# Weight pairs moved in parts of 1 MB, an earlier preparation of the last stage's second block, and two scatter waits changed

### What is the reference?

```python
def _moe_ref(x, w_gate, w_noise, noise, w1, w2):      # x: 2304 x 512, 8 experts of 512 x 1024 x 512
    logits = x @ w_gate
    noisy_logits = logits + np.log1p(np.exp(x @ w_noise)) * noise
    top2 = np.argpartition(-noisy_logits, 2, axis=1)[:, :2]
    top2_w = softmax(noisy_logits of top2)
    ...
    for e in range(E):
        for k in range(2):
            mask = top2[:, k] == e
            h = np.maximum(x[mask] @ w1[e], 0.0)
            out[mask] += top2_w[mask, k, None] * (h @ w2[e])

def _moe2_ref(x, w_in, w_out):                         # w_in 512 x 2048, w_out 2048 x 512
    h = x @ w_in
    g = h * np.cos(h)
    return g @ w_out

def reference(...):
    x = _attn_ref(q, k, v)      # causal products with a decay for each head, batch 4, 8 heads, 576 x 64
    x = _moe_ref(x, ...)
    return _moe2_ref(x, ...)
```

### What does the change do?

Three edits. (1) The first two pair loads are issued after ring chunks 3 and 5 of the front unit instead of after all chunks; each pair's store of 2 MB becomes two of 1 MB, and the three stores of a pair follow three successive ring loads instead of one. (2) In block 0 of the last layer, tiles of block 1 are weighted and transposed in slots 1 and 3 (three and two tiles) instead of slots 2 to 5, the copies, sums and splits follow earlier, and little is left for slot 7; the other blocks' splits and sums shift by a slot too; the first output rows of block 0 are copied out earlier within slot 8; product 2 takes bank 7 and no longer waits for `g_done`, for which tile 3's transpose waits. (3) Scatters of tiles 12 and 13 wait for products 1 and 3 instead of 2 and 3, those of tile 14 for none.

```diff
-PACED = {12: 2, 13: 3, 14: 4}
+PACED = {12: 1, 13: 3}
 ...
         def p_bank(i):
-            return ps[5 + i % 2]
+            return ps[7] if i == 2 else ps[5 + i % 2]
 ...
+            for f in range(2, FE):
+                load_chunk(RING + f, FE + f)
+                if f in (3, 5):
+                    load_pair(f // 2 - 1)
 ...
-            def store_pair(i):
+            def store_pair(i, piece):
                 sp.wait_ge(pair_lo, 3 * (i + 1))
-                sp.dma_start(w1_pairs[i], stage1[i % 2][:, :, :].bitcast(F32)).then_inc(pair_out[i % 2], 16)
-                sp.dma_start(w2_pairs[i], stage2[i % 2][:, :, :].bitcast(F32)).then_inc(pair_out[i % 2], 16)
-
-            for i in range(2):
-                load_pair(i)
+                if piece < 2:
+                    sp.dma_start(w1_pairs[i][:, piece, :], stage1[i % 2][:, piece, :].bitcast(F32)).then_inc(pair_out[i % 2], 16)
+                else:
+                    sp.dma_start(w2_pairs[i], stage2[i % 2][:, :, :].bitcast(F32)).then_inc(pair_out[i % 2], 16)
 ...
                     load_ring(g, f, e_next)
-                    if isinstance(g, int) and 1 < g <= PREP_UNITS + 1 and f == 1:
-                        next_pair(2 * (g - 1) - 1)
-                    if isinstance(g, int) and g <= PREP_UNITS and f == 5:
-                        next_pair(2 * (g - 1))
+                    if isinstance(g, int) and 1 < g <= PREP_UNITS + 1 and f in (1, 2, 3):
+                        store_pair(2 * g - 3, f - 1)
+                    if isinstance(g, int) and 1 < g <= PREP_UNITS and f == 1:
+                        load_pair(2 * g - 1)
+                    if isinstance(g, int) and g <= PREP_UNITS and f in (5, 6, 7):
+                        store_pair(2 * g - 2, f - 5)
+                    if isinstance(g, int) and g < PREP_UNITS and f == 5:
+                        load_pair(2 * g)
 ...
             def ahead(b, p):                                  # ScalarE
                 if b == 0:
+                    if p == 1:
+                        for j in range(3):
+                            prepare(first + j)
                     if p == 2:
-                        prepare(first)
-                        prepare(first + 1)
+                        for j in range(3):
+                            copy_raw(first + j)
                     if p == 3:
-                        copy_raw(first)
-                        copy_raw(first + 1)
-                        prepare(first + 2)
-                    if p == 4:
-                        copy_raw(first + 2)
                         prepare(first + 3)
-                    if p == 5:
-                        copy_raw(first + 3)
                         prepare(first + 4)
                         x2_high(1, 0)
                         x2_high(1, 1)
+                    if p == 4:
+                        copy_raw(first + 3)
+                        copy_raw(first + 4)
+                    if p == 5:
+                        x2_high(1, 2)
                     if p == 6:
-                        copy_raw(first + 4)
-                        x2_high(1, 2)
+                        for at in range(3, 6):
+                            x2_high(1, at)
                     if p == 7:
-                        for at in range(3, 7):
-                            x2_high(1, at)
+                        x2_high(1, 6)
 ...
             def ahead(b, p):                                  # VectorE
                 if b == 0:
-                    if p == 2:
-                        combine(first)
-                        combine(first + 1)
-                    if p in (3, 4, 5):
-                        combine(first + p - 1)
-                    if p == 5:
-                        x2_low(1, 0)
+                    if p == 1:
+                        for j in range(3):
+                            combine(first + j)
+                    if p == 3:
+                        combine(first + 3)
+                        combine(first + 4)
+                        x2_low(1, 0)
+                        x2_low(1, 1)
+                    if p == 4:
+                        x2_sum(1, 0)
+                        x2_sum(1, 1)
+                    if p == 5:
+                        x2_sum(1, 2)
+                        x2_sum(1, 3)
+                        x2_low(1, 2)
                     if p == 6:
-                        x2_low(1, 1)
-                        for i in range(4):
-                            x2_sum(1, i)
+                        for at in range(3, 6):
+                            x2_low(1, at)
                     if p == 7:
-                        for at in range(2, 7):
-                            x2_low(1, at)
+                        x2_low(1, 6)
 ...
             def transpose_x2(n):                              # TensorE
                 pe.wait_ge(x2_done, n + 1)
+                if n == 3:
+                    pe.wait_ge(g_done, 3)
 ...
-                above(pe, g_done, i - 1)
+                if i != 2:
+                    above(pe, g_done, i - 1)
 ...
                     if b == 0:
-                        if p == 2:
-                            transpose_x2(first)
-                            transpose_x2(first + 1)
-                        if p in (3, 4, 5):
-                            transpose_x2(first + p - 1)
+                        if p == 1:
+                            for j in range(3):
+                                transpose_x2(first + j)
+                        if p == 3:
+                            transpose_x2(first + 3)
+                            transpose_x2(first + 4)
```

More of the change, by code:

```diff
@@ L556, in _ @@
                 load_rows(j, 1)
[L557 to L560, removed]
             def load_pair(i):
@@ L565, in load_pair @@
                 sp.dma_start(raw_pair[i % 2][:, :], pairs[i]).then_inc(pair_in[i % 2], 16)
-            def store_pair(i):
+            for f in range(2, FE):
+                load_chunk(RING + f, FE + f)
+                if f in (3, 5):
+                    load_pair(f // 2 - 1)
+            for j in range(FRONT[1], TPU):
+                zero_block((E - 1) * TPU + j)
+            def store_pair(i, piece):
                 sp.wait_ge(pair_lo, 3 * (i + 1))
-                sp.dma_start(w1_pairs[i], stage1[i % 2][:, :, :].bitcast(F32)).then_inc(pair_out[i % 2], 16)
-                sp.dma_start(w2_pairs[i], stage2[i % 2][:, :, :].bitcast(F32)).then_inc(pair_out[i % 2], 16)
-            for i in range(2):
-                load_pair(i)
+                if piece < 2:
+                    sp.dma_start(w1_pairs[i][:, piece, :], stage1[i % 2][:, piece, :].bitcast(F32)).then_inc(pair_out[i % 2], 16)
+                else:
+                    sp.dma_start(w2_pairs[i], stage2[i % 2][:, :, :].bitcast(F32)).then_inc(pair_out[i % 2], 16)
             for j in range(TPU):
                 store_rows(0, j)
[L577 to L580, removed]
             def unit_loads(g):
@@ L623, in _ @@
             for i in range(2):
-                sp.wait_ge(pair_out[i], 32 * (FP // 2))
+                sp.wait_ge(pair_out[i], 48 * (FP // 2))
             load_w1(0)
@@ L843, in pair_high @@
                     if i >= 2:
-                        act.wait_ge(pair_out[i % 2], 32 * (i // 2))
+                        act.wait_ge(pair_out[i % 2], 48 * (i // 2))
                     nc.scalar.activation(stage1[i % 2][:, 0, 0:A_W], src[:, 0:A_W], ACT.Copy).then_inc(pair_hi, 1)
@@ L1002, in ahead @@
                     if p == 6:
-                        x2_high(b + 1, 2)
+                        for at in range(2, 5):
+                            x2_high(b + 1, at)
                     if p == 7:
-                        for at in range(3, 7):
-                            x2_high(b + 1, at)
+                        x2_high(b + 1, 5)
+                        x2_high(b + 1, 6)
             for slot in range(FP):
@@ L1041, in _ @@
                     ahead(b, p)
+                if p == 0 and b == 1:
+                    rows_out(0, 0)
                 turn(slot, 1)
@@ L1046, in _ @@
                 cosine(slot, 2)
-                if p == 0 and b == 1:
-                    rows_out(0, 0)
                 turn(slot, 3)
@@ L1479, in ahead @@
                     if p == 5:
-                        x2_sum(b + 1, 0)
-                        x2_sum(b + 1, 1)
+                        for i in range(4):
+                            x2_sum(b + 1, i)
                     if p == 6:
-                        x2_sum(b + 1, 2)
-                        x2_sum(b + 1, 3)
-                        x2_low(b + 1, 2)
+                        for at in range(2, 5):
+                            x2_low(b + 1, at)
                     if p == 7:
-                        for at in range(3, 7):
-                            x2_low(b + 1, at)
+                        x2_low(b + 1, 5)
+                        x2_low(b + 1, 6)
             for slot in range(FP):
@@ L1533, in _ @@
                 drain(slot, 5, h_sb[2], u3)
```

(4 more changed lines are left out.)

### What did one profiled run look like?

One profiled execution on the slowest core, in us unless ns is written; L12 is line 12 of the kernel. 1 busy time (PEld: TensorE's weight loads), 2 busy tenths in 40 slices (PEclk: granted clock), 3 DMA queues, 4 the chain that ended last, 5 costly groups with the idle time before them and its releaser, 6 DMA issues.

```text
span 988.1 us, 17016 instructions
## 1 busy us (share of the span) xinstructions
PE 958.0 (97%) x6144; PEld 860.2 (87%) x6144; DVE 562.6 (57%) x1118; ACT 477.4 (48%) x889; POOL 95.0 (10%) x93
## 2 busy tenths in 40 slices
PE   8999999799999999999999999989999999999998
PEld 8888889699898998999999989978988898889897
DVE  4788643455544555443332144557777767776665
ACT  1445333344344343333333146557766766666555
POOL 2276500000000000000000032101100000000000
PEclk9999999899999999999999999989999999999999
DMA  9988446558788787764526249858665766556561
GB/s 364 347 317 301 161 169 213 171 221 268 278 311 325 264 308 278 229 259 153 187 78 228 80 151 303 307 196 309 249 240 193 278 256 234 205 188 252 229 234 54
DMA packets 78369, 231.92 MB, mean 235 GB/s; under 512 B 6752, under 2 KB 32608, under 8 KB 71136
## 3 DMA queue, kind: packets, MB, share of 16 engines
q1 hardware_dynamic: 72544, 212.20, 59.6%
q0 software_dynamic: 5760, 18.88, 5.2%
HBM read 168.14 MB, written 62.91 MB: 234 GB/s over the span
## 4 chain that ended last, share of the span: by engine, by line
PE 68%; ACT 8%; DVE 8%; DMA 8%; issue 4%; SPq 2%; POOL 2%; POOLq 0%; DVEq 0%; ACTq 0%
PE ps L1845 13%; PE ps L1659 13%; PE ps L1677 12%; PE ps L1831 10%; DMA gath<-x_slots 5%; PE ps L1762 3%; PE ps L1774 2%; ACT angle L954 2%; PE ps L1809 2%; ACT angle L952 2%; PE ps L1695 2%; DVE angle L1440 2%; PE ps L1580 2%; PE ps L1707 2%; PE ps L1603 2%
## 5 line engine op out<-in xcount | busy, mean ns | idle before, releaser
L1659 PE MATMUL ps<-xs,w_hi 128*128 (+1 forms) x784 | 184.2, 314 | 0.0
L1845 PE MATMUL ps<-w_sb,g_hi 128*128 128x512 f32 x576 | 181.2, 396 | 0.9 <-ACT out_sb L968 0.9
L1270 DVE TENSOR_TENSOR w_lo<-raw,w_hi 128x1024 fp32r<-128x1024 f32 x48 | 58.8, 1226 | 162.6 <-ACT w_hi L793 162.6
L1659 PEld LDWEIGHTS ps<-xs,w_hi 128*128 128x128 f32 x784 | 134.3, 190 | 0.7
L1831 PE MATMUL ps<-x_odd,w_sb 128*128 128x320 f32 x672 | 118.9, 313 | 6.3 <-DVE angle L1440 4.6
L1831 PEld LDWEIGHTS ps<-x_odd,w_sb 128*128 128x128 f32 x672 | 107.8, 190 | 17.7 <-issue 7.0
L1659 PE MATMUL ps<-xs,w_lo 128*128 (+1 forms) x392 | 121.8, 311 | 0.0
L793 ACT ACTIVATE w_hi<-raw 128x1024 fp32r<-128x1024 f32 x48 | 50.9, 1059 | 143.8 <-PE ps L1677 98.7
L1845 PE MATMUL ps<-w_sb,g_lo 128*128 128x512 f32 x288 | 112.7, 391 | 0.0
L1845 PEld LDWEIGHTS ps<-w_sb,g_hi 128*128 128x128 f32 x576 | 101.5, 189 | 10.7 <-issue 1.2
L1677 PE MATMUL ps<-w_hi,hs_hi 128*128 128x512 f32 x245 | 95.9, 391 | 1.0 <-DVE y_sb L1277 1.0
(11 more groups left out here) (193 smaller groups left out, 1616.2 us busy)
## 6 DMA issues: line engine op xcount, KB each, us to landing
w_sb<-w_pairs SPq DMA_DIRECT2D x24, 1792.0 KB, 7.8
w_sb<-w_pairs SPq DMA_DIRECT2D x40, 1024.0 KB, 9.5
raw<-weights SPq DMA_DIRECT2D x64, 512.0 KB
w_pairs<-stage SPq DMA_DIRECT2D x8, 2048.0 KB, 9.8
y_slots<-zeros_sb SPq DMA_DIRECT2D x42, 256.0 KB, 4.1
gath<-x_slots SPq DMA_DIRECT2D x40, 256.0 KB, 6.5
y_slots<-y_sb SPq DMA_DIRECT2D x40, 256.0 KB, 2.1
qk<-qk SPq DMA_DIRECT2D x18, 512.0 KB
```

The costliest lines, as they stand in the source:

```text
L1270: tt(w_lo[:, at], raw[:, f % 2, :], w_hi[:, at].bitcast(F32), ALU.subtract).then_inc(split_done, 1)
L1659: last_one = nc.tensor.matmul(ps[5 + half][:, 0:HALF], w[:, at:at + P], xs[:, bass.ds(g % 2, 1), a, k, half * HALF:(half + 1) * HALF].rear ...
L1845: last_one = nc.tensor.matmul(ps[j][:, :], a[:, slot % 2, part, j * C:(j + 1) * C], w2_sb[slot % 3][:, hl, part * DM:(part + 1) * DM], sta ...
```

### How fast was the old version?

| | |
|---|---|
| time, median of 3 runs | 991.16 us (990.85 to 991.78) |
| profiled execution, its own time | 989.95 us |
| its span | 988.1 us |
| TensorE matmul busy | 958.0 us (97%) |
| VectorE busy | 562.6 us (57%) |
| ScalarE busy | 477.4 us (48%) |
| GpSimd busy | 95.0 us (10%) |
| DMA moved | 231.92 MB, 235 GB/s on average |
| TensorE's mean granted clock | 0.993 |

### What did the forecast say?

The prediction took TensorE to bound the kernel, busy 958.0 of 988.1 us. Its terms, 6 + 3.8 + 4 = 13.8 us with nothing for the scatters, gave 977.4 us, range 972 to 985.

### Faster or slower?

Faster: a run takes 0.69% less time than it did.

| | before | changed |
|---|---|---|
| time, median of 6 runs each | 991.28 us (990.85 to 993.88) | 984.96 us (981.54 to 987.43) |
| profiled execution, its own time | 989.95 us | 986.97 us |
| its span | 988.1 us | 985.2 us |
| TensorE matmul busy | 958.0 us | 959.6 us |
| TensorE's mean granted clock | 0.993 | 0.995 |

The ratio is 0.9931, 95% interval 0.9906 to 0.9955: 6.3 us faster, where 13.8 were forecast. The changed kernel's own times scatter over 6 us; in three executions the mean granted clock was 1.0 (981.54, 983.05 and 983.51 us), in the other three 0.995 (986.42 to 987.43 us).

What follows compares the result with a forecast made beforehand.

Steps and rivals of the forecast that it cites:

- the waits of units 2 to 4: Gathers behind 4 MB issued at once: 3.85 us idle from 220 to 400 us, nearly all expected back, 3.8 us.
- case for slower: Late slot 1 gathers stall ScalarE and TensorE about 12 us, clock falls, 1 MB parts delay gathers: about 996 us; slower 0.04.
- The first pair loads: Start of unit 1: row store back near 2.4 us, SyncE and gather 4 us earlier, clock stays: 4.4 + 1.6, or 6 us.
- The last stage: Spreading work ahead of the second block's first product, less TensorE's transpose waits in slot 1: net 4 us.
- Seven of 8.4 us: Second block's first product: 5.7 us idle from 640 to 680 us plus about 2.7 at low clock; about 7 recovered.
- The cost: Slot 1 of the last stage: three tiles weighted there soon after their last gather's issue; TensorE's transposes wait 2 to 4 us.
- The scatters: Unpaced scatters: the last group waited 2.2 us on VectorE's positions anyway, so no gain.
- first term: Issuing the first pair loads earlier, among the ring loads of 130 to 160 us, wins 6 us at unit 1's start.

### Why was the prediction right in direction and wrong in size?

The change made the kernel 6.3 us faster (991.28 to 984.96 us), where 13.8 were forecast. The main cause of the missing part is one store. The change puts the last 1 MB of each even pair behind ring load 7, directly ahead of eight zero stores (2 MB) in the same queue. With nothing else changed, moving it behind load 6 took the changed kernel from 984.96 to 975.69 us, 9.3 us (7.5 us by the ratios to the kernel before, timed beside each); moving it to load 7 in a kernel with the first pair loads early and the stores in bursts cost 8.8 us.

**How the store costs that.** SyncE issues in program order, and at the end of a unit it now has to issue 3 MB of stores instead of 2 between ring load 7 and the unit's finished rows. The eight zero stores took it 8.98 us instead of 7.08, and where it had waited 1.7 us for the finished rows without the store at load 7, the rows now waited for it. The row store that the copies wait for then took 3.48 us instead of 2.06, and SyncE came 1.85 us later to the first gather of the next unit, counted from ring load 7. TensorE waited four times, 7.1 us in all, where before it waited three times, 3.8 us in all. Twice in the profiled execution the clock fell behind such a wait of up to 1.9 us (granted 0.50, or 1.2 GHz, from 238 to 240 us): 24 matmuls took 5.05 us instead of 3.52, which is 1.5 us each time. Together 7.1 + 3.0 = 10.1 us against 3.8 before, or 6.3 us lost, which is the 7.2 us lead after unit 1 shrunk to 0.9 at unit 5. Whether the clock falls varies from one execution to the next: the changed kernel took 981.5 to 983.5 us in three executions with a mean granted clock of 1.0 and 986.4 to 987.4 us in three with 0.995. The Trainium skill (DMA: Bandwidth & Descriptors, "Queues, rings and completion order") says that on each DMA engine descriptors are consumed in ring order. The traces here fit that, though they would also fit transfers that share the bandwidth: a transfer of 256 KB took 3.48 us right behind 3 MB of stores, 6.40 behind 2 MB of pair loads and 15.14 behind 4 MB, and 2.06 us where SyncE had issued nothing but another row store for over 2 us.

**The step that failed.** The forecast counted 3.8 us for the waits of units 2 to 4, since the gathers would have 1 or 2 MB ahead of them instead of 4. That looked at the gathers behind the odd pairs' stores, and did not follow the even pairs' last piece to where it landed, ahead of the first gather of units 2 to 5. For the gathers it looked at the term was right: with the piece moved to load 6, the early loads and the stores in parts took 980.09 us against 983.9 for the early loads alone, which is 3.8 us. In the change as made, the same term is a loss of 5.6 us by the medians (989.54 against 983.9) and 4.3 by the ratios. The forecast's case for slower did name parts that delay gathers "as before", but not that they could delay others than before.

**The first pair loads.** Forecast 6 us, measured 7.1 with them alone (983.9 us against 990.97; by the ratio's 95% interval 5.4 to 8.8 us). The mechanism was as said: the row store took 2.08 instead of 6.40 us, from its start to the gather behind it passed 6.6 us instead of 10.9, and the clock stayed at 2.4 GHz (granted 1.00 from 170 to 190 us). That is 4.3 us and 1.6 us for the 24 matmuls, close to the forecast's 4.4 + 1.6.

**The last stage.** Forecast 4 us net, measured 2.7 alone (988.3 us). Seven of 8.4 us were to come back at the second block's first product; this is the part that was sized too large. With the new last stage alone the idle time from 640 to 680 us fell from 5.67 to 2.59 us and the clock was still 0.96; the groups of matmuls behind the wait lost 1.8 us to it, before 2.7. So about 4 us came back. The wait of 4.6 us became one of 1.8: VectorE had five splits (3.84 us) to do just ahead of the last cosine chain before that product, and now has one (0.83 us). What is left is that split and the chain itself, which goes from VectorE over ScalarE and back in 2.4 us. No run leaves the last split out, so how much of the 1.8 us could still be won is open. The cost was put at 2 to 4 us in slot 1 and came to 1.8: TensorE waited 0.9, 0.2 and 0.7 us in front of the three tiles' transposes, the last time for gathered rows that took 4.56 us to land (and ScalarE took 0.71 us for a tile, not 0.66). In return the wait of 1.0 us at slot 1's first product, which now has a bank of its own, is gone, a term the sum left out.

**The scatters.** Forecast nothing; alone 990.99 us, ratio 1.0007 (0.9994 to 1.002). The number was right, but not the reason. The wait of 2.2 us for positions was that of an earlier group and ended at 89.45 us. The scatters whose waits were changed waited for TensorE, 3.3 us in all before and 1.7 us after. Why the kernel with this edit alone won nothing all the same is open; in its one trace other delays of GpSimd, of about 1 us each, made up for the shorter waits.

**The sum of the parts.** 990.97 less 1.4 for the early loads with the stores in parts and 2.7 for the last stage is 986.9 us; measured together 984.96 us. Each part's interval is 1.3 us or more to either side, so the 2 us between them are not clear of noise. The rows name one candidate and no run tests it. In the trace of the whole change the first gather behind the scatters was issued at 121.79 us and the clock was 1.00 from 118 to 138 us; without the last-stage and scatter edits it was 123.12 us and 0.91.

**The range.** The measured median lies on the edge of the range of 972 to 985 us, inside it by 0.04 us, which is luck. The chance of 0.93 for faster was put on the right side. The sum itself, 977.4 us, is near what the change gives without the misplaced store (975.69 us), also because a first term 1.1 us too small and a last-stage term 1.3 us too large nearly cancel.

### What carries over to other kernels?

When transfers in one in-order queue are cut up and moved, write down for each piece what will stand directly ahead of and behind it, above all where the queue already has a burst and the next load that an engine waits for is issued behind it. Here the last 1 MB of a pair did no harm behind ring load 6 and cost 7.5 to 9.5 us behind ring load 7, in four units together. Price every new wait of a TensorE-bound kernel with the low clock that may follow it, and time each part of a change alone: here one part hid a gain of some 4 us under a loss twice as large.

### What did the runs show of the hardware that was not expected?

Waits for gathers of only 1.8 to 1.9 us were followed by a lower TensorE clock in some cases and not in others of the same execution: behind the waits that ended at 235.94 and 416.66 us, 24 matmuls took about 5.05 us (granted clock 0.89 in the 15 us around each), behind those of 297.05 and 356.74 us the clock was 1.00. In the profiled execution of the changed kernel, mean clock 0.995, this cost 1.5 us twice and another 1.8 us behind the wait at the second block's first product, 4.8 us in all. The executions with that mean clock took 4.2 us longer in the mean than those with 1.0.

```profile
230.00:245.00 15.00, 13.14 (x64) 11.53 (x63) 7.14 (x10) 6.40 (x10) 0.00 (x0) 0.89 0.79 287
290.00:305.00 15.00, 13.39 (x77) 11.78 (x76) 7.61 (x10) 6.55 (x11) 0.00 (x0) 1.00 0.80 281
350.00:365.00 15.00, 13.28 (x76) 11.67 (x76) 7.61 (x10) 6.96 (x11) 0.00 (x0) 1.00 0.80 290
410.00:425.00 15.00, 13.06 (x65) 11.62 (x65) 6.47 (x9) 5.45 (x9) 0.00 (x0) 0.89 0.75 255
```

SyncE itself was held when much was issued ahead: the eight zero stores at a unit's end took 6.7 to 7.3 us to issue behind a ring load of 512 KB, and 9.0 us with 1 MB more between them. A single one issued among the ring loads took 0.54 us, and up to 1.26 us close behind a pair's stores and load.
